# First weight, constants and a pair of tail values loaded behind tiles of the third batch; one bank copy moved ahead of a high half

**Profiler page.** How to read it: one execution, slowest core, us unless ns; L and a number is a source line. 1 busy time by engine, 2 the same in 40 slices (tenths; PEclk the granted TensorE clock), 3 DMA queues, 4 the chain that set the end, 5 groups by cost and what they waited for, 6 DMA issues and landing times.

```text
span 660.3 us, 10674 instructions
## 1 busy us (share of the span) xinstructions
PE 648.1 (98%) x4092; PEld 568.2 (86%) x4092; DVE 437.3 (66%) x682; ACT 267.9 (41%) x502; POOL 302.7 (46%) x229
## 2 busy tenths in 40 slices
PE   7999999999989999999999999999999999999998
PEld 5888888888878888998999999989999999999996
DVE  5679785184174177037777777777777767777777
ACT  1353566266166256134334433443343333333331
POOL 3468157547377226315544544356445432222232
PEclk9999999999999999999999999999999999999999
DMA  8997404662784607053454444644444558545412
GB/s 326 404 406 266 129 0 167 248 255 108 292 283 145 287 1 287 0 176 138 171 200 191 178 175 176 247 199 176 175 180 182 201 186 314 205 200 199 183 65 95
DMA packets 31009, 129.03 MB, mean 195 GB/s; under 512 B 2800, under 2 KB 12272, under 8 KB 22768
## 3 DMA queue, kind: packets, MB, share of 16 engines
q1 hardware_dynamic: 30528, 128.01, 50.4%
q10 hardware_dynamic: 432, 0.36, 0.2%
HBM read 100.57 MB, written 27.79 MB: 194 GB/s over the span
## 4 chain that ended last, share of the span: by engine, by line
PE 86%; DMA 5%; POOL 4%; DVE 2%; ACT 1%; issue 1%; SPq 0%; ACTq 0%; POOLq 0%
PE psum L1159 29%; PE psum L1135 26%; PE psum L1048 13%; PE psum L1079 12%; DMA qk<-qk 3%; PE psum L1061 2%; PE psum L986 2%; PE psum L1022 1%; DMA o_by_pair<-outs 1%; POOL win L471 1%; POOL qk L467 1%; POOL pieces L501 1%; DMA outs_raw<-w_out 1%; PE psum L1016 1%; PE psum L1000 0%
## 5 line engine op out<-in xcount | busy, mean ns | idle before, releaser
L542 POOL TENSOR_TENSOR gs<-gate,gs 128x384 fp32r<-128x384 f32 x96 | 117.5, 1224 | 224.2 <-ACT gs L718 224.2
L1159 PE MATMUL psum<-o_ring,gs 128*128 128x512 f32 (+1 forms) x870 | 200.7, 389 | 0.0
L1159 PEld LDWEIGHTS psum<-o_ring,gs 128*128 128x128 f32 x870 | 162.2, 188 | 32.9 <-DVE acc L931 0.3
L1135 PE MATMUL psum<-toks,w_ring 128*128 128x384 f32 x1008 | 179.9, 335 | 1.1 <-ACT kept L695 1.1
L1135 PEld LDWEIGHTS psum<-toks,w_ring 128*128 128x128 f32 x1008 | 175.7, 188 | 3.8 <-ACT kept L695 1.7
L1048 PE MATMUL psum<-win,xs 128*128 128x512 f32 x432 | 103.2, 394 | 1.9 <-DVE xs L792 1.9
L718 ACT ACTIVATE gs<-gate 128x384 fp32r<-128x384 f32 x96 | 50.5, 526 | 129.2 <-DVE gate L913 129.2
L901 DVE TENSOR_TENSOR sums<-psum,kept 128x384 f32<-128x384 f32 x72 | 40.1, 558 | 86.1 <-PE psum L1135 85.9
L1048 PEld LDWEIGHTS psum<-win,xs 128*128 128x128 f32 x432 | 79.8, 188 | 18.2 <-DVE xs L792 2.2
L913 DVE SCALAR_TENSOR_TENSOR gate<-sums,gate 128x384 f32<-128x384 f32 x72 | 88.2, 1225 | 2.5
L1079 PE MATMUL psum<-lnT,wout 128*128 128x512 f32 x384 | 88.2, 390 | 0.0
(11 more groups left out here) (80 smaller groups left out, 607.5 us busy)
## 6 DMA issues: line engine op xcount, KB each, us to landing
w_ring<-w_by_pair SPq DMA_DIRECT2D x24, 1792.0 KB, 8.8
o_ring<-o_by_pair SPq DMA_DIRECT2D x24, 1024.0 KB, 4.8
w_by_pair<-pieces SPq DMA_DIRECT2D x8, 1792.0 KB, 8.2
kv<-kv SPq DMA_DIRECT2D x16, 512.0 KB, 13.7
o_by_pair<-outs SPq DMA_DIRECT2D x8, 1024.0 KB, 10.2
qk<-qk SPq DMA_DIRECT2D x15, 512.0 KB, 14.0
out<-acc SPq DMA_DIRECT2D x17, 256.0 KB, 6.7
outs_raw<-w_out SPq DMA_DIRECT2D x8, 512.0 KB, 5.9
```

The costliest lines, as they stand in the source:

```text
L542: pool.tensor_tensor(gs[i % 2][q][:, 1, :], gate[:, n % 2], gs[i % 2][q][:, 0, :].bitcast(F32), ALU.subtract).then_inc(gate_lo, 1)
L1135: last = pe.matmul(bank, w_ring[j][:, w, a, k, :], toks[g % 2][:, t, b, k, :], start=(first and k == 0 and (w, t) == (0, 0)), stop=(last_o ...
L1159: last = pe.matmul(ps_o[(m + part) % 4][:, to], gs[j][q][:, x, cols], o_ring[j][:, w, c, to], start=(c == 0 and (x, w) == (0, 0)), stop=(c ...
```

**Timings so far.**

| what | value |
|---|---|
| median time | 662.07 us |
| time of the profiled execution | 662.16 us |
| its span | 660.3 us |
| PE busy | 648.1 us (98%) |
| DVE, ACT, POOL busy | 437.3, 267.9, 302.7 us |
| granted TensorE clock, all slices | 9 tenths or more |
| issues of the four `win` slices | 15.90 to 20.13 us |
| first issue for the third batch | 24.31 us |
| median from issue to landing, up to 75 us: qk, kv, win | 14.0, 13.7, 14.9 us |
| first-layer matmuls begin | 68.04 us |

**Computes.**

```python
# q, k, v: (4, 8, 576, 64)
scores = np.matmul(q, k.transpose(0, 1, 3, 2)) / np.sqrt(64)
gamma = 1.0 - 2.0 ** (-5.0 - np.arange(8))
D = np.where(rel >= 0, gamma[:, None, None] ** rel, 0.0)      # rel = pos[:, None] - pos[None, :]
x = np.matmul(scores * D, v)                                  # then (2304, 512): heads side by side
h = x @ w_in                                                  # (512, 1024)
solu = h * softmax(h)
x = ((solu - mean) / np.sqrt(var + 1e-6) * g_ln) @ w_out      # (1024, 512)
h = x @ w_in2                                                 # (512, 2048)
g = np.where(h >= 1, h, np.where(h <= -1, 0.0, (h + 1) ** 2 / 4))
out = g @ w_out2                                              # (2048, 512)
```

**Patch.** After the change only the first pair's tail values are loaded with the first two batches. The four slices of `win` are issued one each behind the second, third, fourth and last tile of the third batch, and the second pair's tail values behind the last slice. `ident` and `g_ln` are issued behind the fourth batch. The high parts of `win`, before behind tile 4 of the second batch and tiles 0 to 2 of the third, come behind tiles 0 to 3 of the third. Of the third pair (`i == 2`), the copy of the first bank is made before the last high half of the pair ahead of it instead of after.

```diff
--- before.py
+++ after.py
@@ -262,7 +262,7 @@
 
         PRODUCTS = ((A11, B11, 1), (S1, Z1, 3), (S2, Z2, 5), (A12, B21, 2), (S3, Z3, 4), (S4, B22, 2), (A22, Z4, 6))
 
-        WIN_HI_AT, WIN_LO_AT = ((1, 4), (2, 0), (2, 1), (2, 2)), ((2, 2), (2, 3), (3, 0), (3, 2))
+        WIN_HI_AT, WIN_LO_AT = ((2, 0), (2, 1), (2, 2), (2, 3)), ((2, 2), (2, 3), (3, 0), (3, 2))
 
         def step(b, t):
 
@@ -366,20 +366,24 @@
                         load_qk(b, t)
                         load_kv(b, t)
                 load_qk(b, FULL)
-                load_tail_values(b)
-            for k in range(KM):
-                load_win(k)
-            for dst, src in ((idn, ident), (gln, g_ln)):
-                sp.dma_start(dst[:], src).then_inc(consts_in, 16)
+                if b == 0:
+                    load_tail_values(0)
             for b in range(2, BATCH):
                 for t in range(FULL):
 
                     sp.wait_ge(out_done, step(b - 2, t) + 1)
                     load_qk(b, t)
                     load_kv(b, t)
+                    if b == 2 and t:
+                        load_win(t - 1)
 
                 sp.wait_ge(out_done, step(b - 2, FULL) + 1)
                 load_qk(b, FULL)
+                if b == 2:
+                    load_win(KM - 1)
+                    load_tail_values(1)
+            for dst, src in ((idn, ident), (gln, g_ln)):
+                sp.dma_start(dst[:], src).then_inc(consts_in, 16)
             for i in range(K1 // 2):
                 load_wout(i)
 
@@ -730,7 +734,7 @@
             hi_gate(0, 3)
             for i in range(1, N2 * NP):
                 if i > 1:
-                    for k in range(3):
+                    for k in range(1 if i == 2 else 0, 3):
                         keep(i, k)
                 if i % NP in TOK_AT and i // NP + 1 < N2:
                     hi_toks(i // NP + 1, TOK_AT.index(i % NP))
@@ -738,6 +742,8 @@
                 for q in range(1, 4):
                     ramp_of(i, q)
                     hi_gate(i, q - 1)
+                if i == 1:
+                    keep(2, 0)
                 hi_gate(i, 3)
```

**Forecast.** The prediction took the kernel as bound by TensorE nearly everywhere (PE busy 98% of the span). It summed 662.1 - 1.0 (retention) - 0.9 (bank copy) = 660.2 us, range 659.2 to 661.3 us.

**Outcome.** Run time stayed within half a per cent, down by 0.4%.

The changed kernel takes 659.68 us (median of 6 runs, 659.55 to 660.24); beside it the kernel before took 662.13 us (661.87 to 663.92). The ratio is 0.996 with a 95% interval of 0.9947 to 0.9972: 1.9 to 3.5 us less, 2.45 us by the medians. The forecast was 660.2 us. The two profiled executions took 659.57 us and 662.16 us, with spans of 657.7 us and 660.3 us.

A forecast was written before the change was run, and what follows sets the result against it.

The forecast's parts named there:

- its two terms: Savings summed in the forecast: 1.0 us in the retention, and 0.9 us at the third pair's first bank copy.
- the third batch's q and k would land some 6 us earlier: Retention, third batch: with the first weight queued behind the tiles, its first q and k land some 6 us earlier.
- TensorE's wait of 0.59 us: Third batch of the retention: TensorE's 0.59 us wait goes once q and k land earlier.
- GpSimd would gain less than those 6 us: Retention: first low part waits for ScalarE's first high part; low parts start at 41.8 us, not 42.82, ending at 55.0.
- The 1.0 us for the retention: Third batch: GpSimd's low parts and decays, 13.15 us long, end at 55.0 us instead of 55.97, saving 1.0 us.
- ScalarE's turn: First high part, moved to the third batch's first tile: its turn comes 0.59 us earlier, at 40.8 us.
- The bank copy: Third pair's first bank copy: made ahead of the high half, it saves TensorE's 0.94 us wait and delays nothing.
- The first slice of the weight: First weight's slice 0: issued near 20 us, landing near 35 us, in time.
- The strongest way to slower: Slice 0 lands only at 44.5 us, ScalarE stands, GpSimd ends 2.8 us later: 664.0 us; chance of slower 0.04.
- the constants would end no later than before: Load queue: constants and second weight end no later than before, as the bytes are the same.

**Why the prediction was right, and where its terms were off.**

The prediction was right: 660.2 us forecast with a range of 659.2 to 661.3 us, 659.68 us measured; 1.9 us of gain forecast, 2.45 us measured. Its mechanisms were the right ones, but one of its two terms was too small, and the other came near its size in part by luck.

Two causes of about equal size make the gain, as the runs show. The first is the order of the loads. In the kernel before, the first weight's four slices, 2048 KB, stood in the DMA queue ahead of the third batch's q and k, with 324 KB of tail values and constants (no run moves these apart from the weight). This pinned the retention to a landing. GpSimd decayed the third batch's first q at 36.1 to 37.1 us in every trace with the old loads; the third one landed at 41.5 us in the profiled execution, and when it was decayed GpSimd began its low parts of the weight, at 42.8 us in both traces of the kernel before. The first layer then began at 68.04 and 68.31 us, although TensorE had reached the fourth tile of the second batch 0.62 us earlier in the second of them. With the new loads the first q is decayed at 29.9 to 30.2 us and the low parts begin at 41.6 to 42.1 us. The first layer begins at 66.85 and 67.36 us in the changed kernel, at 67.14 us with the bank copy left where it was, and at 67.11 us with the high parts left where they were. That is 0.7 to 1.5 us, from trace to trace. The second cause is the bank copy of the third pair: the time from the first block product to the end is 377.0 to 377.1 us in the four traces without the move and 375.8 to 375.9 us in the four with it, 1.2 us less.

Point by point:

- That the third batch's q and k would land some 6 us earlier and TensorE's wait of 0.59 us before the first tile of that batch would go was right (decay at 30.09 us instead of 36.44 us, no wait). But the wait was worth little, since 0.47 of the 0.59 us came back at once: a break of 0.61 us that ends at 38.92 us, with no releaser in the profile, now stands in the product of the tile before, so that TensorE takes 3.45 us from the batch's first scores to its second where it took 2.98 us. The break is not made by the new loads. With the bank copy alone moved, or the high parts alone, it stood at the same place (0.79 and 0.61 us), in executions where TensorE came too late to wait for GpSimd there; only in the two traces with that wait is it missing.
- That GpSimd would gain less than those 6 us, since its first low part waits for ScalarE's first high part, was right: it idles 3.82 us before it. I had the low parts begin at 41.8 us and end at 55.0 us; they began at 41.57 us and ended at 54.79 us, of the same length (13.22 us for 13.15 us). Moving the high parts alone, with the old loads, gave 662.06 us against 662.32 us, no measurable difference, so the order of the loads is the part that acts.
- The 1.0 us for the retention was 1.19 us between the first traces of the two kernels, and luck has a part in that. I had ScalarE's turn come 0.59 us earlier, by the wait that goes. It came 0.93 us earlier (40.44 us instead of 41.37 us), because TensorE was already 0.73 us earlier at the fourth tile of the second batch, by chance, since the kernel before was 0.62 us earlier too in its second trace; the change itself gave only the other 0.2 us. What I did not see is that the term is no constant. With the old loads the low parts began at 42.78 and 42.84 us however early TensorE came; with the new loads and high parts they began 10.5 to 10.6 us after TensorE reached that fourth tile, in three traces. Had it come at 31.69 us in the changed kernel as well, they would have begun at 42.3 us by this estimate, 0.5 us earlier than before and not 1.2 us. So the loads give more the earlier TensorE comes.
- The bank copy was mis-sized, 0.94 us for 1.2 us. I read the idle time of the matmuls. The weight loads had stood still for 1.26 us, and that was nearly the time lost. VectorE did not become the next limit, and the high half behind the copy was not late: ScalarE still waits 0.50 us for VectorE before it.
- The first slice of the weight was forecast to be issued near 20 us and to land near 35 us; it was issued at 19.82 us and landed at 35.1 us. The strongest way to slower, that it lands so late that ScalarE stands, did not come: ScalarE began the first high part at 40.44 us, right behind its copy of the state, with no idle time.
- That the constants would end no later than before was wrong and without effect: `ident` landed at 55.5 us instead of 33.6 us, and is first used at 83 us.
- The rest of the 2.6 us between the two spans is 0.17 us in the first layer, too little to follow up.

The same two causes do not show clearly in the medians of all runs of the parts: with the copy alone 662.17 us against 662.32 us, with loads and high parts alone 662.13 us. Both intervals hold the gain seen in the traces. The times of one kernel spread over up to 3.8 us there, much of it with TensorE's clock. Among the runs in which the mean granted clock was 1.000, the copy alone took 1.1 us less than the kernel before (2 runs against 10), loads and high parts 0.8 us less (4 runs), loads and copy together, with the high parts where they were, 1.9 us less (5 runs): there the parts add up. The whole change, run in other groups, gave 2.45 us and, at clock 1.000, 2.8 us. Parts and whole were not run side by side, and what the further 0.5 to 0.9 us are stays open.

**What to carry to other kernels.**

Where one queue brings everything, ask which data the next wait needs and put what is used later behind it; the gain is bounded by the next engine in line, here the one that makes the high part, and a wait for a landing also eats every gain made ahead of it. Before adding up idle times of TensorE, read the row of the weight loads beside that of the matmuls: here 1.26 us stood beside 0.94 us, and 1.2 us were won. A wait that goes can uncover a break that it hid, as the 0.59 us did one of 0.61 us. And when a chain of waits runs through a helper engine, ask how much shorter than the helper's path the main engine's own is: here it was 0.40 us, and when ScalarE's high parts were put one tile earlier in the changed kernel, GpSimd's 3.5 us of head start brought nothing (first layer at 67.11 us, against 66.85 and 67.36 us). When the times of one kernel spread wider than the gain, sort the runs by TensorE's granted clock before comparing medians.

**What the runs showed of the hardware.**

TensorE's clock fell in some executions and not in others, after the same idle time. Windows of the changed kernel's second trace (window, its length, busy time and count of PE, PEld, DVE, ACT, POOL, granted clock, DMA share, GB/s):

```profile
9.00:11.00 2.00, 0.97 (x22) 0.83 (x23) 1.50 (x3) 0.60 (x1) 1.27 (x1) 1.00 1.02 410
11.00:12.00 1.00, 1.00 (x16) 0.88 (x12) 0.80 (x2) 0.00 (x0) 0.12 (x1) 0.67 1.06 434
12.00:14.00 2.00, 2.00 (x22) 1.90 (x22) 1.80 (x4) 0.00 (x0) 1.15 (x1) 0.50 1.01 412
```

and of its first trace:

```profile
9.00:11.00 2.00, 1.03 (x22) 0.92 (x24) 1.73 (x4) 0.60 (x1) 1.27 (x1) 1.00 1.03 418
...
12.00:14.00 2.00, 2.00 (x44) 1.93 (x42) 2.00 (x4) 1.09 (x2) 1.16 (x1) 1.00 1.02 419
```

TensorE was busy for half of the first two microseconds in both; in one the clock then went to 0.50, which is 1.2 of 2.4 GHz, and it did half the matmuls from 12 to 14 us. The traces with the copy alone and with the high parts alone have the same fall there. The same happens near 190 us. The kernel before, second trace:

```profile
185.00:190.00 5.00, 3.20 (x18) 2.52 (x17) 4.04 (x8) 3.04 (x6) 4.16 (x4) 0.96 0.50 102
190.00:195.00 5.00, 5.00 (x17) 3.96 (x16) 3.75 (x9) 2.98 (x6) 1.45 (x4) 0.70 0.92 372
```

and first trace:

```profile
185.00:190.00 5.00, 3.08 (x18) 2.45 (x17) 4.09 (x7) 3.20 (x6) 4.14 (x5) 1.00 0.73 115
190.00:195.00 5.00, 5.00 (x27) 4.23 (x27) 4.16 (x10) 3.03 (x7) 1.47 (x3) 1.00 0.89 368
```

In three of the eight traces (copy alone, and both kernels once more) the stage from the first layer to the first block product was 216.7 to 216.9 us instead of 214.9 to 215.1 us, some 1.7 us longer; each had the fall near 190 us. The profiled executions of the last two took 663.92 and 661.99 us, where most others of the same kernels took 661.4 to 662.3 and 658.8 to 659.4 us: this clock is much of the spread of the times, as the medians by clock of the kernel before say too (661.85 us at 1.000, 662.70 us at 0.997, 664.23 us at 0.995). The Trainium skill, "TensorE: Matmul & The Clock Gate", section "Part 1: The HAM clock gate", says that a less busy TensorE is given half its clock and that the same kernel shows a different number of slow matmuls at its start from run to run. The second agrees with these rows, at 0.50. The first does not tell by itself which execution falls: in the first trace of the kernel before TensorE was busy for only 0.69 us from 9 to 11 us and kept 1.00.

VectorE's decay of v took 0.68 us while GpSimd was idle and 2.19 us beside GpSimd's low part (41.57 to 43.94 us) in the changed kernel:

```profile
38.84 0.68 DVE L774 TENSOR_TENSOR kv<-kv,tables 128x512 f32<-128x512 f32 x1
...
42.29 2.19 DVE L774 TENSOR_TENSOR kv<-kv,tables 128x512 f32<-128x512 f32 x1
```

The Trainium skill, "GPSIMD Engine Reference", section "1. Specifications", says that GpSimd shares its SBUF interfaces with VectorE, with contention among others where a VectorE instruction has two SBUF inputs; this decay has two, and the trace agrees with a factor of 3.2.

What the breaks of 0.28 to 0.88 us are that TensorE shows, with no releaser, mostly at the same places of its program (in the second batch, at its end and at the end of the third) stays open; no run isolated them.
